# Value sums spread by five POOL copies in place of one load, in a fused attention and feed-forward kernel

## What was changed

Three edits. The DMA that writes slots 2 to 11 goes; POOL copies `v_sum` into two slots after each of the normalisations of tiles 5 to 9, and TensorE's wait before an even tile counts these copies. DVE makes the low parts of the first unit's plain weight blocks (`w_lo_a(0)`, `w_lo_b(0)`) after tile 3's masking, where before it did so after tile 1's. ScalarE applies SiLU to `silu[:, 3]` (block C21) ahead of `silu[:, 1:3]`, with a semaphore of its own that DVE's `h21` waits on.

```diff
--- before.py
+++ after.py
@@ -282,6 +282,7 @@
         c21_act = sem("c21_act")
         c21_dve = sem("c21_dve")
         silu_c11_ready = sem("silu_c11_ready")
+        silu_c21_ready = sem("silu_c21_ready")
         silu_ready = sem("silu_ready")
         h_pool = sem("h_pool")
 
@@ -501,8 +502,8 @@
                     pe.wait_ge(v_first_loaded[pr] if pr < FIRST else v_late_loaded[pr % 2], v_count(pr))
                     if s == 0:
                         pe.wait_ge(v_pair_sums, 1)
-                    elif s == 2:
-                        pe.wait_ge(v_first_sums, 16)
+                    elif s < LAST_A:
+                        pe.wait_ge(v_first_sums, s // 2)
                     if pr in (FIRST, FIRST + 1):
                         pe.wait_ge(v_late_sums[pr % 2], 16)
                 pe.wait_ge(prob_t_ready, s + 1)
@@ -751,9 +752,6 @@
             def place_first_sums():
                 nc.scalar.activation(v_s[WIN:, 0:2], v_sum_ps[0][WIN:, :].unsqueeze(1).to_broadcast([P - WIN, 2, DM]),
                                      ACT.Copy).then_inc(v_pair_sums, 1)
-                act.wait_ge(v_sum_ready, 1)
-                act.dma_start(v_s[WIN:, 2:], v_sum[WIN:, 0].unsqueeze(1).to_broadcast([P - WIN, TILES - 2, DM])
-                              ).then_inc(v_first_sums, 16)
 
             def place_late_sums(j):
                 act.wait_ge(v_sum_ready, 2)
@@ -879,10 +877,10 @@
                 nc.scalar.activation(silu[:, 0], part[:, u % 2, 0], ACT.Silu).then_inc(silu_c11_ready, 1)
 
             def silu_rest(u):
+                act.wait_ge(c21_act, u // 2 + 1)
+                nc.scalar.activation(silu[:, 3], silu[:, 3], ACT.Silu).then_inc(silu_c21_ready, 1)
                 act.wait_ge(c12_ready, u + 1)
-                nc.scalar.activation(silu[:, 1:3], part[:, u % 2, 1:3], ACT.Silu)
-                act.wait_ge(c21_act, u // 2 + 1)
-                nc.scalar.activation(silu[:, 3], silu[:, 3], ACT.Silu).then_inc(silu_ready, 1)
+                nc.scalar.activation(silu[:, 1:3], part[:, u % 2, 1:3], ACT.Silu).then_inc(silu_ready, 1)
 
 
             def wout_part_hi(k, i):
@@ -1147,7 +1145,7 @@
 
             def h21(u):
                 dve.wait_ge(p4_done, u + 1)
-                dve.wait_ge(silu_ready, u // 2 + 1)
+                dve.wait_ge(silu_c21_ready, u // 2 + 1)
                 nc.vector.tensor_tensor(h[:, chunks_of(u)[1], 0:T], x_ps(u), silu[:, 3], ALU.mult).then_inc(c21_dve, 1)
 
 
@@ -1208,7 +1206,7 @@
                     inverses(s - 1)
                 if s > VLAG:
                     first_copy_out(s - VLAG - 1)
-                if s == 1:
+                if s == 3:
                     w_lo_a(0)
                     w_lo_b(0)
                 elif s == 4:
@@ -1361,7 +1359,15 @@
             pool.wait_ge(selected, steps)
             first_weight_sums(0)
             for s in range(LAST_A):
+                if 5 < s < 11:
+                    pool.wait_ge(v_first_sums, s - 5)
                 normalise(s)
+                if 4 < s < 10:
+                    c = 2 * (s - 4)
+                    pool.wait_ge(v_sum_ready, 1)
+                    pool.wait_ge(norm_done, s + 1)
+                    nc.gpsimd.tensor_copy(v_s[WIN:, c:c + 2], v_sum[WIN:, 0].unsqueeze(1).to_broadcast([P - WIN, 2, DM])
+                                          ).then_inc(v_first_sums, 1)
             first_weight_sums(1)
             r = raw[0]
             pool.wait_ge(first_out, LAST_A)
```

## What the kernel has to compute

```python
k_sum = k.reshape(B, H, nb, 32, D).max(axis=3)
v_sum = v.reshape(B, H, nb, 32, D).mean(axis=3)
scores_l = scale * q @ k.T, masked to |i - j| < 16
scores_s = scale * q @ k_sum.T + log(32)
a = softmax(concat(scores_l, scores_s))
x = a @ concat(v, v_sum)                 # 1536 x 512
g = x @ w_gate; x = (g * sigmoid(g) * (x @ w_val)) @ w_out
h = x @ w_in
g = where(h >= 1, h, where(h <= -1, 0, (h + 1) ** 2 / 4))
out = g @ w_out2
```

## The kernel as it stood

| what | value |
|---|---|
| time, median of 3 runs | 624.05 us (623.77 to 625.68) |
| profiled execution | 624.35 us, span 622.5 us |
| PE (TensorE) busy | 588.6 us, 95% |
| DVE busy | 479.6 us, 77% |
| ACT busy | 365.0 us, 59% |
| POOL busy | 87.2 us, 14% |
| POOL product of 128x384 (L1345), 36 times | 1333 ns each |
| load `v_s<-v_sum`, one, 640 KB | 13.4 us from issue to landing |
| PE busy from 34 to 41 us of the span | 0.00 us |

### Profiler output for the unedited kernel

How to read it: one execution, slowest core, us unless ns; L and a number is a source line. 1 busy time by engine, 2 the same in 40 slices (tenths; PEclk the granted TensorE clock), 3 DMA queues, 4 the chain that set the end, 5 groups by cost and what they waited for, 6 DMA issues and landing times.

```text
span 622.5 us, 10059 instructions
## 1 busy us (share of the span) xinstructions
PE 588.6 (95%) x3720; PEld 538.7 (87%) x3720; DVE 479.6 (77%) x770; ACT 365.0 (59%) x735; POOL 87.2 (14%) x78
## 2 busy tenths in 40 slices
PE   2958889999999999999999999999999999999997
PEld 2436679888889999999999999999878899998886
DVE  6649698899858656888867756997998569979843
ACT  3845687887865536555554536666565356665532
POOL 4425032324330001222320000000000000000000
PEclk9979999999999999999999999999999999999999
DMA  9968333425112211223222112322212233012212
GB/s 332 308 180 274 99 111 119 131 66 187 35 53 74 63 34 41 93 72 102 85 68 70 51 35 69 113 74 68 68 52 67 102 103 97 23 35 67 68 51 102
DMA packets 32928, 59.77 MB, mean 96 GB/s; under 512 B 3248, under 2 KB 7344, under 8 KB 32880
## 3 DMA queue, kind: packets, MB, share of 16 engines
q1 hardware_dynamic: 32384, 58.21, 29.3%
q10 hardware_dynamic: 496, 0.92, 0.6%
HBM read 54.53 MB, written 3.15 MB: 93 GB/s over the span
## 4 chain that ended last, share of the span: by engine, by line
PE 73%; DVE 13%; ACT 5%; issue 4%; DMA 3%; POOL 1%; SPq 0%; ACTq 0%; POOLq 0%; DVEq 0%
PE ps L524 38%; PE ps L661 17%; PE ps L633 15%; DMA v_s<-v_sum 2%; PE ps L486 1%; ACT prob L773 1%; DVE hid_lo L1163 1%; ACT L879 1%; DVE masked L1050 1%; DVE w_sum L1107 1%; DVE w_sum L1109 1%; DMA k_a<-k_t_dram 1%; PE ps L493 1%; DVE rel L1169 1%; PE ps L471 1%
## 5 line engine op out<-in xcount | busy, mean ns | idle before, releaser
L524 PE MATMUL ps<-x_hi,w_hi 128*128 128x384 f32 x560 | 191.2, 341 | 5.7 <-DVE h L1151 3.1
L524 PE MATMUL ps<-x_lo,w_hi 128*128 128x384 f32 x560 | 187.4, 335 | 0.0
L524 PE MATMUL ps<-x_hi,w_lo 128*128 128x384 f32 x560 | 187.2, 334 | 0.0
L524 PEld LDWEIGHTS ps<-x_hi,w_hi 128*128 128x128 f32 x560 | 105.1, 188 | 10.2 <-issue 4.9
L524 PEld LDWEIGHTS ps<-x_hi,w_lo 128*128 128x128 f32 x560 | 105.2, 188 | 0.4 <-issue 0.2
L524 PEld LDWEIGHTS ps<-x_lo,w_hi 128*128 128x128 f32 x560 | 105.1, 188 | 0.0
L893 ACT ACTIVATE wout_hi<-wout_raw 128x512 fp32r<-128x512 f32 x56 | 35.3, 631 | 95.1 <-PE ps L661 52.0
L661 PE MATMUL ps<-wout_hi,hid_hi 128*128 128x512 f32 x192 | 74.8, 389 | 0.8 <-DVE wout_lo L1157 0.8
L661 PE MATMUL ps<-wout_hi,hid_lo 128*128 128x512 f32 x192 | 75.2, 392 | 0.1
L661 PE MATMUL ps<-wout_lo,hid_hi 128*128 128x512 f32 x192 | 74.8, 390 | 0.0
L1157 DVE TENSOR_TENSOR wout_lo<-wout_raw,wout_hi 128x512 fp32r<-128x512 f32 x56 | 39.4, 704 | 40.1 <-ACT wout_hi L893 39.6
(11 more groups left out here) (105 smaller groups left out, 920.1 us busy)
## 6 DMA issues: line engine op xcount, KB each, us to landing
w_raw<-w_dram SPq DMA_DIRECT2D x80, 256.0 KB, 2.9
wout_raw<-w_dram SPq DMA_DIRECT2D x56, 256.0 KB, 2.6
out_dram<-y_out SPq DMA_DIRECT2D x12, 256.0 KB, 2.1
k_a<-k_t_dram SPq DMA_DIRECT2D x6, 384.0 KB, 6.8
v_s<-v_rows_dram SPq DMA_DIRECT2D x6, 384.0 KB, 14.8
v_a<-v_rows_dram SPq DMA_DIRECT2D x6, 384.0 KB, 3.7
k_raw<-k_t_dram SPq DMA_DIRECT2D x3, 512.0 KB, 4.5
q_a<-q_t_dram SPq DMA_DIRECT2D x6, 256.0 KB, 6.5
```

Of the source, the lines that this page charges most:

```text
L524: last = nc.tensor.matmul(dst, lhs, rhs, start=start and kk == 0 and i == 0, stop=kk == 1 and i == 2, skip_group_check=not start)
```

## Measured

New time over old: 0.9887, so faster.

The changed kernel took 617.81 us (median of 4 runs, 616.90 to 618.77), the kernel before 624.87 us in the same comparison (623.77 to 626.07). The ratio is 0.9887, 95% interval 0.9860 to 0.9914: 7.1 us faster.

The account below looks back on a forecast made before the run. TensorE's in-order wait for the value-sum load in the first attention stage was taken to lie on the path that sets the end. 7.42 + 1.2 - 1.8 + 0.3 = 7.1 us gained: 617.0 us, range 614.8 to 620.0.

Parts of the forecast that it names:

- The lag of 1.8 us for the copies: First attention stage: copies of about 1.65 us fill POOL, tiles 9 to 11 are normalised late, 1.8 us lost.
- The gain from the load, 7.42 us of idle time and 1.2 us of low clock: First attention stage, tile 2's value product: TensorE's 7.42 us wait and about 1.2 us of low clock go, 8.6 us gained.
- The 0.3 us for the low parts made later: First normalisation on POOL: weight low parts no longer run beside it, 1.04 us instead of 1.40, 0.3 us gained.
- Nothing for the activation order: ScalarE's activation order: it moves no work off ScalarE and is worth nothing visible.
- The way to a slower kernel: POOL copies at 3.5 ns an element, 3.6 us each, last normalisation some 3 us later: 627 us; slower given 0.03.
- Loads that should be in time: First attention stage: tile loads and second batch's keys should be in time, since the removed load shared the full DMA engines.

Follow-up runs that it names:

- near copies: The changed kernel with the activation order put back, 618.31 us, and the changed kernel with the first unit's low parts put back, 618.22 us.

## Afterwards

### Why the prediction was right, and where its account failed

The forecast was 617.0 us, the measurement 617.81 us; the direction and the size of 7.1 us are right. The main cause of the outcome is the one named: the single load that wrote the value sums to ten slots landed 13.41 us after issue, and TensorE, in program order, stood idle 7.42 us for it; five POOL copies took the wait away. With the load kept and the two small edits made, the kernel took 624.45 us beside 625.07 us for the kernel before (ratio 0.9992, 0.9980 to 1.0004), so the gain comes from the copies in place of the load. In the two profiled executions the stage from tile 5's to tile 11's normalisation fell from 21.44 to 15.36 us, 6.1 us.

Where the last microsecond of the 7.1 lies is not shown. The profiled executions are 5.6 us apart; the changed kernel's (618.77 us) was 1.0 us above its median, the other's (624.35 us) 0.5 us below its own. Two things vary between executions by as much. The start-up, from the first scores to the value sums' copy, took 18.3 us in the changed kernel's trace and 17.3 and 17.4 us in two near copies of that kernel. And the wait for the load was the shortest in the profiled execution of the kernel before: in the traces of two other kernels that keep the load, the kernel before with the two small edits and the kernel before without the 1e-9 addition, TensorE stood idle 8.2 and 8.3 us, its low clock lasted about 5 us in place of 3, and the stage took 23.0 us.

**The lag of 1.8 us for the copies: right size, wrong cause.** The prediction reckoned that a copy takes about 1.65 us and that POOL is then full with a normalisation and a copy per tile. A copy took 1.04 us, and POOL stood idle 0.39 us a tile, waiting for DVE. What set the pace of 2.59 us a tile, in place of 2.02, was DVE: its addition of 1e-9 to the softmax sums, four numbers a partition, took 0.75 to 0.84 us instead of 0.16 because it ended only when POOL's copy ended. With a reduction in place of the tensor_scalar (it leaves the 1e-9 out, nothing else changes) the instruction took 0.16 us beside the copies, DVE and TensorE went at 2.02 us a tile, and the kernel took 615.97 us, 1.8 us less than the changed kernel and 2.3 us less than near copies of it timed beside it. POOL's own limit, a pace of 2.29 us, only appeared then, and it cost little: with zeros in place of the sums, so that POOL had no copies at all, the kernel took 615.33 us. So the step that failed is that POOL would be full and would set the pace; the effect reckoned from it was worth about 0.6 us, and that a hold on DVE had the size of the term is luck. The prediction looked at the time of the added work on its own engine and not at what that work would hold on another; the table had no row for it, but the 1.40 us normalisation beside DVE's low parts was a sign that the two engines hold each other, and the prediction used it for 0.3 us and no further.

**The gain from the load, 7.42 us of idle time and 1.2 us of low clock: right.** With the load gone and the hold gone too, the stage took 13.03 us, 8.4 us less than the 21.44 us before; the prediction had 8.6. No run separates the two parts, and the 21.44 us are those of one execution; against the 23.0 us of the two other traces with the load it would be 10 us. Nor did the low clock always go: in the changed kernel's profiled execution it was 0.50 for three microseconds at the end of the stage, when TensorE had been busy 3.29 of 6 us, but in the other three executions the mean clock was 1.0. It cost nothing there: from tile 5's normalisation to DVE's product in the first feed-forward phase it took 55.4 us in this trace, and as long in the one of the kernel with the activation order put back, whose clock stayed full. DVE was busy 2.97 of those 3.00 us, so it and not TensorE sets the pace there.

**The 0.3 us for the low parts made later: not seen.** The prediction took the low parts away from the first normalisation and asked for nothing where they went. The first normalisation did take 1.04 us instead of 1.40, but the third one took 1.40 us instead of 1.04, beside the moved work. With the move undone alone the kernel took 618.22 us (617.31 to 618.76), against 617.81 us (616.90 to 618.77).

**Nothing for the activation order: right.** With it undone alone the kernel took 618.31 us (617.45 to 619.19), and two units of the first feed-forward phase took 19.3 us with either order.

**The way to a slower kernel**, copies at 3.5 ns an element or 3.6 us each: they took 1.04 us, 1.0 ns an element. The 384-element product that this price came from reads two tensors and took from 1.01 to 1.93 us, 1.33 us in the mean; it was no bound for a copy of one tensor.

**Loads that should be in time: right.** No tile load ended a wait in this stage. The second batch's keys landed 15.9 us after issue (median) in place of 18.3; with no cost for the sums at all, the keys of the second batch, landing at 38.45 us, become the next limit, at a kernel time of 615.33 us.

The measured sum for the stage is 8.4 us for the load less 2.3 us for the held addition (15.36 less 13.03 us), 6.1 us, where the prediction had 8.6 less 1.8. Four additions were held, each by about 0.6 us, which is about the same. That the total came within 0.8 us is better than the terms: the cause of one was wrong, one of 0.3 us was not seen, and 1 us of the measured gain stands in no term.

The version to keep is the changed kernel with the reciprocal taken of the sums themselves: 614.24 us, ratio 0.9820 (0.9807 to 0.9834). Each sum holds the exponential of its row's own maximum, which is 1, and 1e-9 added to a number of at least 1 does not change it in fp32. Of its 3.6 us over the changed kernel, 1.7 us also come when the addition is left out of the kernel before (623.31 us beside 625.00 us), and 1.9 us only beside the copies.

### What to carry to other kernels

Work moved to an idle engine is to be priced twice: by its length there, and by the instructions on the neighbour engine that end only when it ends. Here a 0.16 us addition on four numbers became the limit of a stage beside a 1.04 us copy; such tiny instructions are the ones to look at first, and another form of the same instruction, or none, frees them. A small broadcast that several consumers wait for did badly here as a transfer while the DMA engines were full: as a whole it was waited for 7.42 us, in five pieces its issues kept the issuing engine for 3.62 us, and behind other loads in one queue its first piece took 17.43 us. A stage measured in one trace is one execution: the same stage with the load in it took 21.4 us in one trace and 23.0 us in two others.

### What the runs showed of the hardware

- A POOL instruction can hold one of DVE until it ends, depending on DVE's kind of instruction. Beside a POOL copy from SBUF to SBUF, a fp32 `TENSOR_SCALAR` of 128x4 took 0.84 us instead of 0.16 and ended with the copy; a `TENSOR_REDUCE` (0.16 us) and a `RECIPROCAL` (0.18 us) of the same size started and ended inside the copy. The Trainium skill, SBUF — State Buffer, section "Who interferes with whom", says that copies, casts and tensor_scalar on DVE can take the pair of ports that it shares with GpSimd, that the pair is held for a whole instruction, and that tensor_reduce on trn2 never takes it; the traces agree for tensor_scalar, for the length of the hold and for tensor_reduce; no run here has a DVE copy or cast from SBUF to SBUF beside a POOL copy. The other way round, POOL's normalisation took 1.40 or 1.93 us in place of 1.04 where DVE's `w_lo` subtractions ran beside it.
- The record of a held instruction is long, not late: the addition's begins at 35.42 us with no idle time before it and shows 0.84 us of busy time. DVE's busy time rose by 2.4 us in the changed kernel without any added work. Busy time in a profile can be waiting.
- POOL copied 32x1024 fp32 in 1.04 us, as long as its product of 128x512.
- A DMA issue of 128 KB took ScalarE 0.62 us (median of five), and five in a row kept it for 3.62 us. Loads that could start at nearly the same time landed by the queue they stood in: the first pair of sums 17.43 us after the sums were ready in the queue with 1.5 MB of keys ahead, while in ScalarE's own queue pieces of 128 KB took 8.9 us (median of five, 8.1 to 11.1), with the engines full in both cases.
- TensorE ran at half clock for about 3 us behind a stretch in which it was only partly busy (3.29 of 6 us), not just behind full idle time, and in one execution of the changed kernel out of four. Behind the wait for the load it ran at half clock for about 3 us in one trace (7.42 us idle before) and about 5 us in two others (8.18 and 8.30 us idle before).
